# Weight splits of the prologue on three engines, activations kept in residue order, and a leaky step that reads PSUM

### Which function is being tuned?

```python
def _attn_ref(q, k, v):
    B, H, S, D = q.shape            # 4, 8, 576, 64
    window, dilation = 32, 4
    scores = 1.0 / np.sqrt(D) * np.matmul(q, k.transpose(0, 1, 3, 2))
    pos = np.arange(S)
    rel = pos[:, None] - pos[None, :]
    mask_plain = (rel >= 0) & (rel < window)
    mask_dil = (rel >= 0) & (rel < window * dilation) & (rel % dilation == 0)
    masks = np.stack([mask_plain if h < H // 2 else mask_dil for h in range(H)], axis=0)
    scores = np.where(masks[None, :, :, :], scores, -1000000000.0)
    scores = scores - np.max(scores, axis=-1, keepdims=True)
    attn = np.exp(scores)
    attn = attn / (np.sum(attn, axis=-1, keepdims=True) + 1e-09)
    return np.matmul(attn, v)

x = attn_out.transpose(0, 2, 1, 3).reshape(B * S, H * D)      # 2304 x 512
h = x @ w_in;  g = np.maximum(0.01 * h, h);  x = g @ w_out    # 512 -> 2048 -> 512
out = (((x @ w1) * (x @ w2)) @ w3) @ w_last                   # 512 -> 1024 -> 1024 -> 512
```

### Which lines change?

- The attention inputs of group 0 are loaded first. The two simpler masks are made before the splits, the third ("C") later in `tmp`, before the group that first uses it.
- In the prologue ScalarE casts the even ring blocks and VectorE the odd ones, and VectorE makes every `w_lo`; GpSimd makes the low part of the query, in the prologue and in the batches.
- `x_hi` and `x_lo` keep the dilated heads' columns in residue order with one operation per head, and the plain heads are written in that order too by a strided view; the copy of y writes its columns back in token order.
- ScalarE copies h scaled by 0.01, and VectorE takes the maximum of that and PSUM.
- In a batch, scores come two slots earlier, the transposes three slots after them instead of two, and the values four instead of three.

```diff
@@ -83,8 +83,8 @@
 def batch_schedule(g):
-    scores = 16 + 3 * g
-    return scores, scores + 2, scores + 3
+    scores = 14 + 3 * g
+    return scores, scores + 3, scores + 4
 def groups_at(step, slot):
@@ -129,7 +129,7 @@
...
-        return [("ring", 0), ("m", 0), ("qk", 0), ("v", 0), ("m", 1), ("m", 2), ("m", 3), ("ring", 1), ("qk", 1)]
+        return [("qk", 0), ("m", 0), ("ring", 0), ("v", 0), ("m", 1), ("qk", 1), ("m", 2), ("m", 3), ("ring", 1)]
...
@@ -208,6 +209,10 @@
         def blocks(b, s):
...
+        def high_blocks(b, s):
+            return blocks(b, s) - (2 * CF + LEAD) // 2
         def groups(b, g):
@@ -243,7 +248,7 @@
         def wait_unit_copied(eng, b, u):
...
-            done, per = {"h": (h_copied, HF), "x1": (x1_lo_made, KD), "a": (a_copied, CF), "b": (c_made, CF)}.get(
+            done, per = {"h": (g_made, HF), "x1": (x1_lo_made, KD), "a": (a_copied, CF), "b": (c_made, CF)}.get(
...
@@ -342,23 +347,24 @@
...
-            def special_masks():
-                for n, kind in enumerate(MASKS):
-                    if kind == "Z":
-                        pool.affine_select(out=mask[:, n, :], in_=mask[:, n, :], compare_op=ALU.is_ge, fill=MASKED,
-                                           base=-WINDOW, pattern=[[1, TK]], channel_multiplier=0).then_inc(consts, 1)
-                    if kind == "C":
-                        late, early = probs[:, 0, 0, :], probs[:, 0, 1, :]
-                        pool.memset(probs[:, 0, 0:2, :], 0.0).then_inc(consts, 1)
-                        pool.wait_ge(consts, 7)
-                        pool.affine_select(out=late, in_=late, compare_op=ALU.is_ge, fill=1.0, base=PIECE - 1,
-                                           pattern=[[0, TK]], channel_multiplier=-1).then_inc(consts, 1)
-                        pool.affine_select(out=early, in_=early, compare_op=ALU.is_ge, fill=MASKED, base=-PIECE - WINDOW,
-                                           pattern=[[1, TK]], channel_multiplier=0).then_inc(consts, 1)
-                        pool.wait_ge(consts, 9)
-                        pool.tensor_tensor(early, early, late, ALU.mult).then_inc(consts, 1)
-                        pool.wait_ge(consts, 10)
-                        pool.tensor_tensor(mask[:, n, :], mask[:, n, :], early, ALU.add).then_inc(consts, 1)
+            for n, kind in enumerate(MASKS):
+                if kind == "Z":
+                    pool.affine_select(out=mask[:, n, :], in_=mask[:, n, :], compare_op=ALU.is_ge, fill=MASKED,
+                                       base=-WINDOW, pattern=[[1, TK]], channel_multiplier=0).then_inc(consts, 1)
+            def crossing_mask():
+                n = MASKS.index("C")
+                late, early = tmp[0:TQ, TMP - 1, 0:TK], tmp[0:TQ, TMP - 1, TK:2 * TK]
+                pool.memset(tmp[0:TQ, TMP - 1, 0:2 * TK], 0.0).then_inc(late_consts, 1)
+                pool.wait_ge(late_consts, 1)
+                pool.affine_select(out=late, in_=late, compare_op=ALU.is_ge, fill=1.0, base=PIECE - 1,
+                                   pattern=[[0, TK]], channel_multiplier=-1).then_inc(late_consts, 1)
+                pool.affine_select(out=early, in_=early, compare_op=ALU.is_ge, fill=MASKED, base=-PIECE - WINDOW,
+                                   pattern=[[1, TK]], channel_multiplier=0).then_inc(late_consts, 1)
+                pool.wait_ge(late_consts, 3)
+                pool.tensor_tensor(early, early, late, ALU.mult).then_inc(late_consts, 1)
+                pool.wait_ge(late_consts, 4)
+                pool.tensor_tensor(mask[:, n, :], mask[:, n, :], early, ALU.add).then_inc(late_consts, 1)
             def low_ring(count, slot, raw_slot):
@@ -371,80 +377,86 @@
...
+            def low_q(b, g):
+                t = g % 2
+                pool.wait_ge(k_lo_made, groups(b, g))
+                pool.tensor_tensor(qk_hi[64:P, t, 0:QCOLS], qk_raw[64:P, g % ATTN_RAW, 0:QCOLS],
+                                   qk_hi[64:P, t, 0:QCOLS].bitcast(F32), ALU.subtract).then_inc(q_lo_made, 1)
+                pool.wait_ge(q_lo_made, groups(b, g))
             def low_k(b, g):
...
             for i in range(-1, PRE_STEPS):
+                for kind, x in pre_items(i):
+                    if kind == "qk":
+                        low_k(0, x)
+                        low_q(0, x)
...
-                for kind, x in pre_items(i):
-                    if kind == "ring":
-                        low_ring(x + 1, x % RING, PRE_LOADS.index((kind, x)) % RAW)
-                    if kind == "qk":
-                        low_k(0, x)
-                    if (kind, x) == ("qk", 0):
-                        special_masks()
+                if i == 0:
+                    crossing_mask()
+            pool.wait_ge(w_lo_made, 2 * CF + LEAD)
             def batch(b, last):
...
+                        low_q(b + 1, g)
...
-                        low_ring(blocks(b, s + LEAD), (s + LEAD) % RING, (s + LEAD) % RAW)
+                        low_ring(high_blocks(b, s + LEAD), (s + LEAD) % RING, (s + LEAD) % RAW)
...
-        def x_pieces(x, e, g):
+        def x_piece(x, e, g):
...
-            if 2 * c < H // 2:
-                return [(o, x[rows, c, SEG * m:SEG * m + SEG].rearrange("p (j i) -> p j i", j=2))]
-            pieces, i = [], 0
-            while i < SEG:
-                pos = SEG * m + i
-                n = min(TQ - i % TQ, RUN - pos % RUN)
-                token = DILATION * (pos % RUN) + pos // RUN
-                pieces.append((o[:, i // TQ, i % TQ:i % TQ + n], x[rows, c, token:token + DILATION * (n - 1) + 1:DILATION]))
-                i += n
-            return pieces
+            if 2 * c >= H // 2:
+                return o, x[rows, c, SEG * m:SEG * m + SEG].rearrange("p (j i) -> p j i", j=2)
+            per = SEG // DILATION
+            return (o.rearrange("p j (i r) -> p r j i", r=DILATION),
+                    x[rows, c, :].rearrange("p (r n) -> p r n", r=DILATION)[:, :, per * m:per * m + per].rearrange(
+                        "p r (j i) -> p r j i", j=2))
...
         def _(dve):
-            def high_first(p):
+            def split_first(p):
...
-                dve.wait_ge(w_landed[n % RAW], 16 * (n // RAW + 1))
-                if p >= RING:
-                    dve.wait_ge(block_used, p - RING + 1)
-                dve.tensor_copy(w_hi[:, p % RING, :], w_raw[:, n % RAW, :]).then_inc(w_hi_made, 1)
+                if p % 2 == 1:
+                    dve.wait_ge(w_landed[n % RAW], 16 * (n // RAW + 1))
+                    if p >= RING:
+                        dve.wait_ge(block_used, p - RING + 1)
+                    dve.tensor_copy(w_hi[:, p % RING, :], w_raw[:, n % RAW, :]).then_inc(w_hi_made, 1)
+                    dve.wait_ge(w_hi_made, p // 2 + 1)
+                else:
+                    dve.wait_ge(w_hi_first, p // 2 + 1)
+                dve.tensor_tensor(w_lo[:, p % RING, :], w_raw[:, n % RAW, :], w_hi[:, p % RING, :].bitcast(F32),
+                                  ALU.subtract).then_inc(w_lo_made, 1)
             def high_ring(b, s):
...
-            def low_q(b, g):
-                t = g % 2
-                dve.wait_ge(qk_hi_made, groups(b, g))
-                dve.tensor_tensor(qk_hi[64:P, t, 0:QCOLS], qk_raw[64:P, g % ATTN_RAW, 0:QCOLS],
-                                  qk_hi[64:P, t, 0:QCOLS].bitcast(F32), ALU.subtract).then_inc(q_lo_made, 1)
             def mask_and_max(b, g):
...
-                    dve.wait_ge(consts, 12)
+                    dve.wait_ge(consts, 7)
+                if isinstance(b, int) and b == 0 and g == GROUPS // 2:
+                    dve.wait_ge(late_consts, 5)
...
@@ -474,14 +486,15 @@
             def low_x(b, g):
...
-                    for (product, low), (_, high) in zip(x_pieces(x_lo, e, g), x_pieces(x_hi, e, g)):
-                        last = dve.tensor_tensor(low, product, high.bitcast(F32), ALU.subtract)
+                    (product, low), (_, high) = x_piece(x_lo, e, g), x_piece(x_hi, e, g)
+                    last = dve.tensor_tensor(low, product, high.bitcast(F32), ALU.subtract)
...
             def leaky(b, f):
-                dve.wait_ge(h_copied, of(HF, b, f))
-                t = tmp[:, f % TMP, :]
-                dve.scalar_tensor_tensor(out=t, in0=t, scalar=0.01, in1=t, op0=ALU.mult, op1=ALU.max).then_inc(g_made, 1)
+                u = f
+                dve.wait_ge(h_scaled, of(HF, b, f))
+                t = tmp[:, f % TMP, :].rearrange("p (h n) -> p h n", h=2)
+                dve.tensor_tensor(t, unit_ps[u % 2][:, :, 0:HALF], t, ALU.max).then_inc(g_made, 1)
             def low_g(b, f):
...
@@ -518,9 +531,9 @@
...
-                        {"ring": high_first, "m": low_first, "qk": lambda g: low_q(0, g)}[kind](x)
-            first_items(-1, ("ring", "m", "qk"))
+                        {"ring": split_first, "m": low_first}[kind](x)
+            first_items(-1, ("ring", "m"))
             for i in range(PRE_STEPS):
...
@@ -529,10 +542,7 @@
...
-                if i < LATE:
```

(32 more changed lines are left out.)

### What does the profiler show before the change?

How to read it: one execution, slowest core, us unless ns; L and a number is a source line. 1 busy time by engine, 2 the same in 40 slices (tenths; PEclk the granted TensorE clock), 3 DMA queues, 4 the chain that set the end, 5 groups by cost and what they waited for, 6 DMA issues and landing times.

```text
span 897.7 us, 17828 instructions
## 1 busy us (share of the span) xinstructions
PE 858.5 (96%) x6432; PEld 839.0 (93%) x6432; DVE 552.3 (62%) x968; ACT 348.5 (39%) x945; POOL 468.5 (52%) x352
## 2 busy tenths in 40 slices
PE   4878999999999999999999999999999999999998
PEld 2666799999999999999999999999999999999998
DVE  6999666756788156866787155865788255422540
ACT  4656334434554134434554134434455133101211
POOL 6665455655455355655456355655556345534540
PEclk9998999999999999999999999999999999999999
DMA  9654233454444323444443423444343422323201
GB/s 261 167 146 137 92 133 96 122 131 114 119 122 121 114 82 96 122 121 120 122 121 107 128 72 107 122 121 120 111 120 97 147 72 83 86 80 91 74 2 54
DMA packets 56926, 99.83 MB, mean 111 GB/s; under 512 B 6656, under 2 KB 16896, under 8 KB 56832
## 3 DMA queue, kind: packets, MB, share of 16 engines
q1 hardware_dynamic: 54528, 93.87, 37.6%
q10 hardware_dynamic: 2304, 4.72, 1.4%
HBM read 91.75 MB, written 6.82 MB: 110 GB/s over the span
## 4 chain that ended last, share of the span: by engine, by line
PE 85%; DVE 10%; issue 3%; ACT 1%; DMA 1%; SPq 1%; DVEq 0%
PE unit_ps L803 77%; PE o_ps L749 3%; DVE stats L462 2%; PE turn_ps L736 2%; PE score_ps L728 1%; PE score_ps L727 1%; DVE probs L466 1%; DVE qk_hi L439 1%; DVE probs L450 1%; DVE stats L457 1%; DVE x_lo L478 1%; DMA qk_raw<-attn_qk 1%; DVE w_hi L434 1%; PE unit_ps L764 1%; DVE pt_lo L471 1%
## 5 line engine op out<-in xcount | busy, mean ns | idle before, releaser
L366 POOL TENSOR_TENSOR w_lo<-w_raw,w_hi 128x512 fp32r<-128x512 f32 x240 | 352.5, 1474 | 337.2 <-DVE w_hi L434 299.7
L803 PE MATMUL unit_ps<-x_hi,w_hi 128*128 128x288 f32 x1024 | 221.4, 298 | 3.1 <-ACT tmp L575 3.1
L803 PE MATMUL unit_ps<-x_lo,w_hi 128*128 128x288 f32 x1024 | 219.2, 296 | 0.0
L803 PE MATMUL unit_ps<-x_hi,w_lo 128*128 128x288 f32 x1024 | 219.2, 296 | 0.0
L803 PEld LDWEIGHTS unit_ps<-x_hi,w_hi 128*128 128x128 f32 x1024 | 164.4, 189 | 3.6 <-issue 3.6
L803 PE MATMUL unit_ps<-g_hi,w_hi 128*128 128x288 f32 x768 | 167.1, 299 | 0.0
L575 ACT ACTIVATE tmp<-unit_ps 128x576 f32<-128x576 f32 (+1 forms) x120 | 77.9, 649 | 228.5 <-PE unit_ps L803 218.9
L803 PEld LDWEIGHTS unit_ps<-x_hi,w_lo 128*128 128x128 f32 x1024 | 165.0, 189 | 0.0
L803 PEld LDWEIGHTS unit_ps<-x_lo,w_hi 128*128 128x128 f32 x1024 | 164.9, 189 | 0.0
L803 PE MATMUL unit_ps<-g_lo,w_hi 128*128 128x288 f32 x768 | 164.4, 296 | 0.0
L803 PE MATMUL unit_ps<-g_hi,w_lo 128*128 128x288 f32 x768 | 164.3, 296 | 0.0
(11 more groups left out here) (53 smaller groups left out, 956.6 us busy)
## 6 DMA issues: line engine op xcount, KB each, us to landing
w_raw<-w SPq DMA_DIRECT2D x80, 256.0 KB, 2.9
qk_raw<-attn_qk SPq DMA_DIRECT2D x96, 208.0 KB, 3.8
w_raw<-w_in SPq DMA_DIRECT2D x64, 256.0 KB, 3.0
w_raw<-w_out SPq DMA_DIRECT2D x64, 256.0 KB, 2.6
w_raw<-w_c SPq DMA_DIRECT2D x32, 256.0 KB, 2.7
v_raw<-attn_v SPq DMA_DIRECT2D x48, 128.0 KB, 3.6
out_t<-tmp ACTq DMA_DIRECT2D x16, 288.0 KB, 2.8
w_raw<-w_last SPq DMA_DIRECT2D x8, 256.0 KB, 5.6
```

The lines of the kernel that those rows point to most:

```text
L366: pool.tensor_tensor(w_lo[:, slot, :], w_raw[:, raw_slot, :], w_hi[:, slot, :].bitcast(F32), ALU.subtract).then_inc(w_lo_made, 1)
L803: last = pe.matmul(unit_ps[u % 2][:, half, 0:HALF], w[:, s % RING, cols], m[:, k0 + k, half * HALF:(half + 1) * HALF], start=first and k = ...
```

### What were the times without the change?

| | before |
|---|---|
| time, median of 3 (lowest to highest) | 897.8 us (897.75 to 899.48) |
| span of the profiled execution | 897.7 us |
| PE busy | 858.5 us (96%) |
| DVE busy | 552.3 us (62%) |
| POOL busy | 468.5 us (52%) |
| ACT busy | 348.5 us (39%) |
| chain that ended last | PE 85%, DVE 10%, issue 3% |
| w_lo split, L366 on POOL, x240 | 352.5 us, 1474 ns each |
| w_hi cast, L434 on DVE, x218 | 117.4 us, 545 ns each |
| leaky, L484 on DVE, x64 | 54.3 us, 848 ns each |

### What happened to the run time?

The kernel now needs 2.3% less time.

The changed kernel takes 879.0 us (median of four, 878.5 to 879.6) where the kernel before took 898.2 in the same series: a ratio of 0.9774, 95% interval 0.976 to 0.9788, 19.2 us less.

What follows compares the result with a forecast made beforehand. The prediction took VectorE to bound the prologue and TensorE, 99 to 100% busy, the rest from about 100 us. It summed 11 us in the prologue and 3 us in the batches to 884 us, range 876 to 893.

Steps and rivals of the forecast that it cites:

- 11 us in the prologue: Prologue: it should end 11 us earlier, as VectorE's sum falls by 9 to 15 us.
- 3 us behind it: Three batches with attention inside: about 1 us gained in each, 3 us in the sum.
- VectorE is the engine without slack in the prologue: Prologue: VectorE is busy 9.73 of 10 us, beside 6.90 on ScalarE, so the change can earn almost only there.
- 5 to 8 us of hold-ups off: Prologue: GpSimd gives up 29.5 us and takes about 14, so VectorE's operations wait 5 to 8 us less.
- The query split is the largest thing taken off, 14.0 us: Prologue: the change takes 14.0 us of query splits from VectorE; GpSimd takes about 14 us of queries.
- Eleven casts, about 5 us: Prologue: eleven of 22 casts leave VectorE, about 5 us; ScalarE gains about 7 us of casts.
- The low weight splits cost VectorE 12 to 19 us: Prologue: 22 low weight splits are added to VectorE, 12 to 19 us, some 12 of it uncontended.
- a step of 6 us at the least: Prologue: with ScalarE's added casts and TensorE's own work, a group's step can hardly go below 6 us from 6.9.
- The short pieces of x, about 4 us; the start, at most 1 us: Prologue: fewer short pieces of x save VectorE about 4 us; masks and query loads first give at most 1 us.
- About 1 us a batch from the later transposes: Three batches with attention: one slot more per transpose removes short waits for normalised rows, about 1 us a batch.
- Leaky as a maximum with PSUM: nothing: Leaky step: the bank is freed about 1 us later, inside a slot of 3.2 us, so no effect.
- a slower kernel by a full ScalarE: Prologue: ScalarE becomes the limit, each step costs 0.5 us more, about 903 us; chance of slower 0.04.

### Why the forecast of the time held and its reasons only in part

The forecast was 884 us, from 11 us in the prologue and 3 us behind it; measured were 879.0 us, with 13.7 and 7.3 us. The time lay in the range (876 to 893), and both terms were too small. That the sum came so near is in part luck: the query split was priced too high, and the shared casts and the hold-ups too low.

**The main cause.** In the old prologue VectorE was full, and much of its time was waiting: its 96x4 operation, the product that normalises and the query split, which all work in SBUF, stood still until GpSimd's operation beside them had ended. The largest single part of the gain is the small-looking one, that ScalarE casts every second weight block: alone on the old kernel it made the prologue 10.3 us shorter, of 13.7 in all (the prologue ended at 95.3 instead of 105.6 us) and brought the time to 0.9906 of the old, 8.5 us less. It took 3.9 us of casts from VectorE, but 9.9 us from three of VectorE's other groups, whose work did not change. A block that ScalarE has cast can be split by GpSimd early in the step, beside the reduction and the VectorE operations that read PSUM, which aren't held up; a block that VectorE casts is split just behind that cast, where the normalising waits for it. That these hold-ups set the prologue's length is shown by a run of the old kernel in which GpSimd's split was only 16 columns wide for 16 of the 22 blocks, which leaves out the low part of w3, and VectorE had all its work: the prologue became 14.9 us shorter. That the cast works by the moved time of the split is seen in the steps of the run with shared casts: the 96x4 operation took 0.17 us and the product 0.69 us in the four steps without a cast on VectorE, and 0.98 us or more and 1.37 us or more in the eight with one. No run shifted the split alone.

**"VectorE is the engine without slack in the prologue": right.** It was busy for 9.73 of the 10 us from 40 to 50 us. Over the prologue the sum of its larger groups fell from 96.7 to 80.9 us, 15.8 us where 9 to 15 had been forecast, and a step between two maskings from 6.87 to 5.82 us on average. The forecast's own terms (14, 5 and 4 us off, 5 to 8 us of hold-ups off, 12 to 19 us on) give 9 to 19 us, so its upper end was added up too low.

**"The query split is the largest thing taken off, 14.0 us": the step that failed.** Those 14.0 us were half hold-up. Put back on VectorE in the changed prologue, the twelve splits took 7.9 us, and the prologue ended 1.5 us later. The low parts of the weights, put back on GpSimd, changed nothing (ratio 0.9754 against 0.9774, intervals overlapping). With both moves undone, 10.8 of the 13.7 us stayed. The forecast gave its largest price to the query split; both moves are worth 2.9 us together.

**"Eleven casts, about 5 us": mis-sized.** The casts themselves were right, 3.9 us, but they brought 10.3. A duration on a held-up engine was taken as the price, and what the same cast sets off on the other engine was left out. The forecast's own rows had the hold-up (1.14 us for a 96x4 operation), and counted 5 to 8 us for it in all; three runs on the old kernel took more from the 96x4 operation, the product and the query split together: 9.9 us with the shared casts, 16.5 with GpSimd's split made short, 20.4 with it moved to VectorE.

**"The low weight splits cost VectorE 12 to 19 us": right.** They took 18.5 us in the changed kernel. The forecast's 12 us without hold-ups was too low: the shortest took 0.69 us, 15 us for 22. And on the old kernel this addition alone made the prologue 6.6 us shorter, since the same three groups gave back 20.4 us for its 16.3. GpSimd lost the same 22 splits: what counts is the pair of engines, and not the sum of one.

**The parts don't add up: they take away the same waits, and TensorE comes next.** Shared casts alone 10.3 us, GpSimd's weight splits to VectorE alone 6.6, residue order alone 2.0, the start alone 1.3: 20.2 us of parts for a whole of 13.7. Unhindered, the 96x4 operation takes 0.16 us, the product 0.69 and the query split 0.55, so of the 43.5 us of these three groups about 27 were waiting; the first two parts alone took off 9.9 and 20.4 us, more than there was, so they cannot both count in full. The next limit was near as well. From 15 us to the end of the prologue the chain of work that ended last lay on VectorE for 63.9 us and on TensorE for 6.8 in the kernel before, and on each for about 27 in the changed one. With less VectorE in the way, TensorE was busy 8.5 to 10 of each 10 us from 30 us on, where it had 6.66 at the worst before, and every variant of the changed prologue ended between 91.3 and 94.9 us. The forecast had named this, as a step of 6 us at the least; it was 5.8. How much of the missing 6.5 us is due to either was not measured.

**"The short pieces of x, about 4 us; the start, at most 1 us": right in size.** The low parts of x took 3.7 us less on VectorE (12.1 to 8.4), and alone on the old kernel that made the prologue 2.0 us shorter; the start alone made it 1.3 us shorter.

**"About 1 us a batch from the later transposes": right in kind, too small.** With the old schedule put back in the changed kernel, the span behind the prologue was 788.8 us against 784.8, so 4.0 us for three batches. The waits of TensorE's transposes there were visible before the forecast, 5.8 us of the 16.6 in all. The other 3.3 us behind the prologue are not settled: traces of kernels that differ only in the prologue have 791.7 to 793.3 us behind it, a spread of 1.6 us, and the query split that left VectorE in the batches and the leaky step were not run alone.

**"Leaky as a maximum with PSUM: nothing", "a slower kernel by a full ScalarE": the first not tested, the second not seen.** ScalarE had at most 8.88 of 10 us in a stretch of the changed prologue, and from 15 us on it held the chain for 7.5 us, where it had 1.4 before. It came closer to being the limit and did not become it.

### What carries over to other kernels?

Where VectorE and GpSimd both work from SBUF, price an operation by what stands beside it: look in the timeline for short operations that last until the other engine's end, and move the start of the long one into a stretch where VectorE reads PSUM, before moving work from engine to engine. A part undone from the finished kernel shows its worth only if no other part covers for it; undo such parts together, and run each alone on the old kernel as well.

### What did the runs show of the hardware?

**Some of VectorE's operations wait for a whole operation of GpSimd.** A 96x4 operation on VectorE took 1010 ns on average beside GpSimd's splits and 256 ns with them made short; single ones took 0.16 us. The 96x512 product with both operands in SBUF took 0.69 us or about 1.4 us, with a GpSimd operation beside it. The reduction over 96x512 took 682 ns in every one of these kernels. This agrees with the Trainium skill, page "SBUF — State Buffer", section "Who interferes with whom", by which VectorE instructions with two SBUF inputs and those in a two-port mode contend with GpSimd for a shared port pair, whole instructions at a time, and a reduction doesn't. I had expected the effect, and had not expected that it made up a sixth or more of VectorE's time in the prologue (16.5 to 20.4 of 96.7 us).

**A write of ScalarE with a step of four floats costs.** The copy of y from PSUM, 128x576, took 0.65 us before:

```profile
894.48 0.65 ACT L575 ACTIVATE tmp<-unit_ps 128x576 f32<-128x576 f32 x1 [5.75 <-PE unit_ps L803]
```

and with its columns written back in token order:

```profile
872.97 1.18 ACT L583 ACTIVATE tmp<-unit_ps 128x576 f32<-128x576 f32 x1 [5.20 <-PE unit_ps L818]
```

It stands on the path once, at the very end, 0.5 us. By the Trainium skill, page "SBUF — State Buffer", section "Door 1: The DMA port swizzle", SBUF has lines of 16 bytes and each access that goes to a new line pays for it; four floats are 16 bytes, so at this step each write is on a line of its own, and the measurement agrees with that. The same passage gives four fp32 as how far one can stride for free; here a step of four was not free. No run here tried another step.
